# The end of the second layer: the last two quotients reordered and halved, and query tiles turned in other steps

**Profiler page.** The page is one execution under the profiler, slowest core; times in us unless marked ns, Lnnn a source line. Parts: engine busy times, 40 slices in busy tenths (PEclk is TensorE's granted clock), DMA queues, the critical chain, the costliest instruction groups (busy, mean ns, idle before and its releaser), DMA issues.

```text
span 643.8 us, 9969 instructions
## 1 busy us (share of the span) xinstructions
PE 629.6 (98%) x3574; PEld 511.4 (79%) x3575; DVE 386.7 (60%) x596; ACT 353.1 (55%) x715; POOL 360.0 (56%) x296
## 2 busy tenths in 40 slices
PE   8998899999999999999999999999999999999996
PEld 4776678888888888888888887888888888888885
DVE  4787742222242222242222269999889889988885
ACT  4886832222232222232222368887787777887774
POOL 3555644444444444444444456777777777677763
PEclk9999999999999999999999999999999999999999
DMA  9999995000000000000000050000010000100001
GB/s 243 194 229 254 257 369 226 0 1 0 0 1 0 0 0 0 0 0 0 0 0 0 21 208 0 2 2 0 1 66 2 0 1 2 66 1 0 1 1 66
DMA packets 56180, 35.59 MB, mean 55 GB/s; under 512 B 38225, under 2 KB 47441, under 8 KB 55633
## 3 DMA queue, kind: packets, MB, share of 16 engines
q1 hardware_dynamic: 56144, 35.13, 19.1%
HBM read 31.98 MB, written 3.15 MB: 55 GB/s over the span
## 4 chain that ended last, share of the span: by engine, by line
PE 88%; DVE 5%; DMA 3%; ACT 1%; issue 1%; POOL 1%; DVEq 0%; ACTq 0%; POOLq 0%
PE psum L1042 16%; PE psum L1044 16%; PE psum L1043 16%; PE psum L1118 6%; PE psum L1120 6%; PE psum L1119 6%; PE psum L1015 5%; PE psum L1017 5%; PE psum L1016 5%; DMA arena<-in_q 3%; PE psum L1003 2%; PE psum L957 1%; PE psum L978 1%; PE psum L987 1%; POOL w_in L465 1%
## 5 line engine op out<-in xcount | busy, mean ns | idle before, releaser
L1042 PE MATMUL psum<-xh,w_in 128*128 128x512 f32 (+1 forms) x480 | 187.4, 390 | 0.8 <-POOL w_in L465 0.8
L1044 PE MATMUL psum<-xh,w_in 128*128 128x512 f32 (+1 forms) x480 | 186.8, 389 | 0.0
L1043 PE MATMUL psum<-xl,w_in 128*128 128x512 f32 (+1 forms) x480 | 186.8, 389 | 0.0
L465 POOL TENSOR_TENSOR w_o<-raw,w_o 128x512 fp32r<-128x512 f32 x84 | 108.7, 1294 | 117.4 <-ACT w_o L610 84.8
L820 DVE TENSOR_TENSOR arena<-psum,arena 128x512 f32<-128x512 f32 x36 | 24.9, 691 | 189.8 <-PE psum L1044 189.8
L465 POOL TENSOR_TENSOR w_in<-raw,w_in 128x1024 fp32r<-128x1024 f32 x36 | 86.3, 2397 | 72.0 <-ACT w_in L571 72.0
L1042 PEld LDWEIGHTS psum<-xh,w_in 128*128 128x128 f32 x480 | 90.1, 188 | 20.4 <-POOL w_in L465 1.2
L1044 PEld LDWEIGHTS psum<-xh,w_in 128*128 128x128 f32 x480 | 90.1, 188 | 19.0
L1043 PEld LDWEIGHTS psum<-xl,w_in 128*128 128x128 f32 x480 | 90.1, 188 | 18.5
L610 ACT CAST w_o<-raw 128x512 fp32r (+1 forms) x36 | 22.4, 624 | 125.8 <-PE psum L1017 125.8
L528 POOL TENSOR_TENSOR arena<-arena 128x512 f32<-128x512 f32 x48 | 62.3, 1298 | 44.0 <-ACT arena L683 44.0
(11 more groups left out here) (81 smaller groups left out, 998.9 us busy)
## 6 DMA issues: line engine op xcount, KB each, us to landing
arena<-in_v SPq DMA_DIRECT2D x24, 192.0 KB, 5.2
arena<-in_moe_w_in SPq DMA_DIRECT2D x1, 4096.0 KB, 16.7
raw<-in_moe_w_gate SPq DMA_DIRECT2D x3, 1024.0 KB, 8.3
raw<-in_moe_w_val SPq DMA_DIRECT2D x3, 1024.0 KB, 7.6
raw<-in_moe_w_out SPq DMA_DIRECT2D x1, 3072.0 KB, 11.1
out<-raw SPq DMA_DIRECT2D x12, 256.0 KB, 2.2
arena<-in_q SPq DMA_DIRECT2D x4, 512.0 KB, 5.9
raw<-in_moe_w_out SPq DMA_DIRECT2D x4, 512.0 KB, 5.9
```

What stands on the lines that cost most here:

```text
L465: nc.gpsimd.tensor_tensor(dst[LO], src, dst[HI].bitcast(F32), ALU.subtract).then_inc(lo_done, 1)
L1042: mm(bank, wh, xh[:, m, tok], start=(m == 0), stop=False)
L1043: mm(bank, wh, xl[:, m, tok], start=False, stop=False)
L1044: last = mm(bank, wl, xh[:, m, tok], start=False, stop=(m == KT - 1))
```

**Timings so far.**

| what | before |
|---|---|
| device time, median of 3 | 645.59 us (644.86 to 646.23) |
| profiled execution's own time | 645.53 us |
| its span | 643.8 us |
| PE busy | 629.6 us (98%) |
| DVE busy | 386.7 us (60%) |
| ACT busy | 353.1 us (55%) |
| POOL busy | 360.0 us (56%) |
| mean granted TensorE clock, share of full speed | 1.0 |

**Computes.**

```python
def _moe2_ref(x, w_in, w_out, a, b):
    h = x @ w_in                       # x: 1536 x 512, w_in: 512 x 2048
    h2 = h * h
    h3 = h2 * h
    P = a[0] + a[1] * h + a[2] * h2 + a[3] * h3
    Q = 1.0 + np.abs(b[0]) * np.abs(h) + np.abs(b[1]) * h2
    g = P / (Q + 1e-06)
    return (g @ w_out).astype(np.float32)   # w_out: 2048 x 512

def reference(**kwargs):
    # q, k, v: 2 batches x 8 heads x 768 positions x 64
    attn_out = _attn_ref(**attn_kwargs)
    x = np.ascontiguousarray(attn_out.transpose(0, 2, 1, 3)).reshape(B * S, H * D)
    x = _moe_ref(x=x, **moe_kwargs)
    return _moe2_ref(x=x, **moe2_kwargs)
```

**Change tried.** For the second layer's tile 46, the last but one, VectorE computes the fraction before the numerator of tile 47 rather than after it; ScalarE, ahead of the reciprocal of tile 47, writes the high part; VectorE writes the low part after the numerator. The quotient of tile 47 is computed in two halves of 256 tokens, each with its own high and low part, and TensorE waits for the second half's before the third of the four token groups. In attention, query tile 3 is turned in steps 6 and 8 instead of 8 and 9, and tile 4 in steps 9 and 10 instead of 10 and 13; the order in which the tiles are loaded, and the buffers they use, follow from the order of turning.

```diff
--- before.py
+++ after.py
@@ -248,7 +248,7 @@
         N2 = NBLK * FT2
         LAG = 3
         K_STEPS = [3, 4, 5, 6, 7, 8]
-        Q_STEPS = {2: (1, 2), 3: (8, 9), 4: (10, 13), 5: (15, 16)}
+        Q_STEPS = {2: (1, 2), 3: (6, 8), 4: (9, 10), 5: (15, 16)}
 
         WEIGHTS_BEHIND = [13, 15, 18, 20]
 
@@ -696,6 +696,11 @@
                 nc.scalar.activation(r_bank(m), tmp[:, 0, u], ACT.Exp, bias=float(np.log(LN_SCALE)),
                                      scale=-1.0).then_inc(r_ready, 1)
 
+            def high_part(m):
+                act.wait_ge(g_ready, m + 1)
+                act.wait_ge(w_o_free, N1 + m + 1)
+                nc.scalar.mul(hid[:, m % 2, HI], r_bank(m), -1.0).then_inc(hid2_hi, 1)
+
             def y2_out(b):
                 if b >= 2:
                     act.wait_ge(out_done[b % 2], 16 * NT * (b // 2))
@@ -736,6 +741,7 @@
                     first_reciprocal(m - 1)
                 cut_high2_out(m - 2)
                 if m == N2:
+                    high_part(m - 2)
                     first_reciprocal(m - 1)
             y2_out(NBLK - 1)
 
@@ -874,35 +880,52 @@
                 nc.vector.scalar_tensor_tensor(out=p, in0=p, scalar=coef[:, 1:2], in1=h, op0=ALU.add,
                                                op1=ALU.mult).then_inc(p3_ready, 1)
 
-            def quotient(m):
+            def fraction(m, n, at=slice(0, TOKENS)):
                 u = m % 2
-                d, p, r = tmp[:, 1, u], tmp[:, 2, u], r_bank(m)
+                d, p, r = tmp[:, 1, u, at], tmp[:, 2, u, at], r_bank(m)[:, at]
                 dve.wait_ge(r_ready, m + 1)
                 nc.vector.scalar_tensor_tensor(out=d, in0=d, scalar=Q0, in1=r, op0=ALU.add,
                                                op1=ALU.mult).then_inc(e_ready, 1)
-                dve.wait_ge(e_ready, m + 1)
+                dve.wait_ge(e_ready, n + 1)
                 nc.vector.scalar_tensor_tensor(out=r, in0=d, scalar=-2.0, in1=r, op0=ALU.add,
                                                op1=ALU.mult).then_inc(f_ready, 1)
-                dve.wait_ge(f_ready, m + 1)
+                dve.wait_ge(f_ready, n + 1)
                 dve.wait_ge(p3_ready, m + 1)
                 nc.vector.scalar_tensor_tensor(out=r, in0=p, scalar=coef[:, 0:1], in1=r, op0=ALU.add,
                                                op1=ALU.mult).then_inc(g_ready, 1)
-                dve.wait_ge(g_ready, m + 1)
+
+            def high_part(m, n, at=slice(0, TOKENS)):
+                dve.wait_ge(g_ready, n + 1)
                 dve.wait_ge(w_o_free, N1 + m + 1)
-                nc.vector.tensor_scalar(hid[:, u, HI], r, -1.0, None, ALU.mult).then_inc(hid2_hi, 1)
-                dve.wait_ge(hid2_hi, m + 1)
-                nc.vector.scalar_tensor_tensor(out=hid[:, u, LO], in0=r, scalar=-1.0,
-                                               in1=hid[:, u, HI].bitcast(F32), op0=ALU.mult,
+                nc.vector.tensor_scalar(hid[:, m % 2, HI, at], r_bank(m)[:, at], -1.0, None,
+                                        ALU.mult).then_inc(hid2_hi, 1)
+
+            def low_part(m, n, at=slice(0, TOKENS)):
+                dve.wait_ge(hid2_hi, n + 1)
+                nc.vector.scalar_tensor_tensor(out=hid[:, m % 2, LO, at], in0=r_bank(m)[:, at], scalar=-1.0,
+                                               in1=hid[:, m % 2, HI, at].bitcast(F32), op0=ALU.mult,
                                                op1=ALU.subtract).then_inc(hid2_ready, 1)
+
+            def quotient(m):
+                fraction(m, m)
+                high_part(m, m)
+                low_part(m, m)
 
             numerator(0)
             numerator(1)
             quotient(0)
             y1_low(NBLK - 1)
-            for m in range(2, N2):
+            for m in range(2, N2 - 1):
                 numerator(m)
                 quotient(m - 1)
-            quotient(N2 - 1)
+            fraction(N2 - 2, N2 - 2)
+            numerator(N2 - 1)
+            low_part(N2 - 2, N2 - 2)
+            for i in range(2):
+                half = slice(i * (TOKENS // 2), (i + 1) * (TOKENS // 2))
+                fraction(N2 - 1, N2 - 1 + i, half)
+                high_part(N2 - 1, N2 - 1 + i, half)
+                low_part(N2 - 1, N2 - 1 + i, half)
 
         @block.tensor
         def _(pe):
@@ -1109,6 +1132,8 @@
                 pe.wait_ge(w_o_lo, N1 + m + 1)
                 pe.wait_ge(hid2_ready, m + 1)
                 for t in range(NT):
+                    if m == N2 - 1 and t == NT // 2:
+                        pe.wait_ge(hid2_ready, m + 2)
                     if m == 0:
                         pe.wait_ge(y1l_copied, KT * (NBLK - 1) + t + 1)
                     elif first:
```

**Forecast.** The prediction took TensorE to bound the kernel nearly throughout, short of work only where it waits. It summed 1.3 us at the end and 1.2 us in attention to 2.5 us, so 643.1 us, range 642.1 to 644.6.

**After the run.** Change in run time: -0.33%.

| what | before | after |
|---|---|---|
| device time, median of 9 runs each | 645.80 us (644.86 to 648.42) | 643.59 us (642.78 to 644.99) |
| ratio after / before, 95% interval | | 0.9967 (0.9956 to 0.9978) |
| profiled execution, own time / span | 645.53 / 643.8 us | 644.27 / 642.2 us |
| first matmul of the first layer starts | 78.25 us | 78.54 us |
| from the start of the last into-hidden matmul to the end of the span | 16.66 us | 14.79 us |

The kernel is 0.33% faster by the medians, 2.2 us. The last two lines divide the spans of the two profiled executions: up to the last into-hidden matmul (627.14 us before, 627.41 after) the changed kernel is 0.27 us behind, and from there to the end it is 1.87 us ahead. (The spans are given to 0.1 us.

A forecast was written before the change was run, and what follows sets the result against it.

The forecast's parts named there:

- 1.3 us at the end: End of the second layer: kernel ends 1.3 us earlier, with six matmuls, not twelve, behind the last quotient.
- 1.2 us in attention: Attention: earlier turning removes waits of 1.7 us; net 1.2 us after the costs of moved turn and load.
- idle 0.40 us: VectorE, tile 46: idle before the numerator of tile 47; the fraction can fill it.
- the last quotient then starts about 0.9 us earlier: End: tile 46's low part ends about 1.0 us earlier, so tile 47's quotient starts about 0.9 us earlier.
- no sooner: End: the last quotient, in halves, ends near 637.6, no sooner than before.
- the ten half operations: Last quotient in halves: estimated 0.45 us an operation, ending 4.6 us after its start.
- six matmuls behind them, not twelve: Behind the last quotient: six matmuls taking 1.4 us instead of twelve taking 2.8.
- 0.42 us twice for ScalarE's copy: Attention: TensorE waits 0.42 us twice for a query half turned one step before its scores; earlier turning removes both.
- 0.84 us for the last query tile: Attention: TensorE waits 0.84 us for the tile loaded only after tile 4's buffer comes free; earlier turning removes it.
- 0.5 us for the turn and the load that move to earlier steps: Attention costs: about 0.2 us net for a turn moved to step 6, perhaps 0.3 us for tile 3 needed sooner.
- if what follows attention moves with it: Condition on attention's net 1.2 us: what follows attention must move earlier with it.
- from a light step to a full one: Attention: a turn moves from a light step to step 6, already full, costing about 0.2 us net.

**Why the total was right and its two halves were not.**

The main cause of the measured 0.33% (645.80 to 643.59 us) is the end of the second layer, and it is shown: with the end changed alone the kernel took 643.65 us against 645.23 (ratio 0.9964, 0.9948 to 0.9980), with the query steps changed alone 645.30 against 645.23 (0.9993, 0.9980 to 1.0007). The forecast was 643.1 us, made of 1.3 us at the end and 1.2 us in attention. The total came out within its range, and that is partly luck: the end gave about 0.5 us more than forecast and attention 1.2 us less, and the two errors partly cancel.

**The end: 1.3 us forecast, 1.8 to 1.9 us measured; right mechanism, one term too small.** From the last into-hidden matmul to the end of the span it takes 14.79 us instead of 16.66. Putting the fraction of the last but one tile into VectorE's idle 0.40 us and giving its high part to ScalarE is worth 1.26 us by itself (15.40 us with only that changed), halving the last quotient 0.5 to 0.6 us (16.04 us with only that changed). The step of the forecast that was mis-sized is "the last quotient then starts about 0.9 us earlier": it starts 1.28 us earlier (632.87 less the 0.27 us by which this trace runs late, against 633.88). The idle 0.40 us and the high part's 0.72 us make 1.12, and the forecast, which allowed 0.9, names no cost for the difference. Handing the high part to ScalarE costs nothing: it is written from 631.09 to 631.68 us, while VectorE is at the numerator until 632.29. The other 0.16 us come from overlap. Where two VectorE operations do not depend on each other, the second starts before the first has ended: the fraction starts 0.61 us after the start of the low part ahead of it (628.11, 628.72), where dependent 0.69 us operations start about 0.72 us apart (627.39, 628.11 for a high part and its low part in the same trace). The new order has four such places in this chain (0.61 to 0.67 us apart) where the old one had two. So the last quotient's second half ends 0.4 us sooner than the whole one did before, and not "no sooner", as the forecast had it. The other terms held: 4.55 us for the ten half operations (forecast 4.6), and six matmuls behind them, not twelve, which is 1.27 us from the first start to the last instead of 2.59: 1.32 us less, where the forecast had 1.4.

**Attention: 1.2 us forecast, none measured.** The forecast subtracted the waits that TensorE showed, 0.42 us twice for ScalarE's copy and 0.84 us for the last query tile, and added 0.5 us for the turn and the load that move to earlier steps. The first two waits did go. What failed is the step from "the tile's buffer comes free earlier" to "the tile is there earlier", and with it the condition "if what follows attention moves with it". In three places the time went into other waits:

- The last query tile was issued 2.4 us earlier (53.7 us instead of 56.1) and landed at the same time, 61.6 us, because it now took 7.9 us instead of 5.5. A megabyte of gate weights had been issued 3.0 us ahead of it (50.68 us), and a value window just before it. With those weights issued after the tile, it landed in 4.7 us and the wait was gone: shown. The Trainium skill, in "DMA: Bandwidth & Descriptors", section "Queues, rings and completion order", says that each DMA engine consumes the descriptors of one queue in ring order; these landings agree with that.
- Turning query tile 3 two steps earlier put its load ahead of a key tile's, which then took 6.7 us instead of 5.5 and made TensorE wait 0.98 us at step 7 (1.55 us with the end as before, 0.41 us with the gate weights loaded later). The key tile landed at 38.0 to 38.3 us in all three; what differs is when TensorE came to it. With tile 3 left in its old steps this wait was gone: shown. A smaller one, for tile 3 itself at step 8, stays with the old steps (0.22 to 0.44 us).
- The turn taken out of step 13 had been filling a wait: VectorE copies the value sums of the second batch just before, in step 12 (1.25 us), and is late with the transposed probabilities. Without the turn TensorE waits 1.01 us. A wait of 0.74 to 1.01 us is there in all four traces in which that turn was moved. From one product with the probabilities to the next TensorE takes 3.63 us there in the kernel after, and 3.62 us in a trace with the old steps (the halved quotient alone), where the turn stands in between and the wait is only 0.28 us: taking the turn out gave nothing. In the kernel before it is 4.05 us, with another wait of 0.42 us whose cause the trace doesn't name. The forecast, which moved the turn from a light step to a full one for 0.2 us net, had looked at the load of the steps and not at this wait.

Behind the first two stands the load traffic: the DMA engines' busy share is 0.94, 1.00 and 1.23 in the three stretches of 3 us between 50 and 59 us of the trace after, and 1.13, 1.06 and 0.72 in the trace before. The start of attention varies by chance by 1.8 us between traces (the turn of step 1 at 21.27 to 23.09 us), yet with the old query steps the first layer begins at 78.09 to 78.55 us in four traces, and in the trace that was a microsecond early there the wait for the last tile was 1.39 us: early steps wait for their loads. Loading the gate weights later freed the last tile and, as far as the landings tell, made TensorE wait 2.99 us for a value window, after which the granted clock fell to 0.50; the kernel took 645.95 us against 645.79 (1.0007). So in that trace removing one of these waits moved it to another load.

What stays open: whether the new query steps are worth a few tenths of a microsecond either way. The interval of the run with them alone holds 1.3 us faster to 0.5 us slower, so it doesn't rule out the forecast's 1.2 us by itself; but with the end changed the kernel is as fast without them (0.9964 of before) as with them (0.9967), and in no trace with new steps does the first layer start more than 0.7 us earlier than in the trace before (77.58 to 78.54 us against 78.25, and 80.63 with the gate weights later). Nor do the runs tell how much of the loss with the gate weights later is the wait and how much the clock in the executions that weren't profiled. An order of the weights' load that holds up neither the last tile nor the value windows was not tried.

**What to carry to other kernels.**

Issuing a load earlier need not remove the wait for it: read the time from issue to landing and what was issued ahead of it, and if that time grows by what the issue gained (here 2.4 us), the traffic is the bound. Before moving work out of a step, see what the engine would wait for there without it; work that fills a wait is free. At the very end of a kernel it is otherwise, each microsecond counts in full: let idle time take work that is ready, give a step to an idle engine, and halve the last chain so that less work stands behind its end, even if the chain itself gets longer (here 4.55 us for 3.65, against 1.32 us less behind it).

**What the runs showed that I had not expected.**

- Half an operation costs more than half: 0.42 us for 256 columns against 0.69 for 512 on VectorE, with one operand in PSUM or one there and one in SBUF, so by these two sizes about 0.15 us of each is fixed (2 x 0.42 - 0.69). The Trainium skill, "VectorE: DVE Perf Modes", section "The TRN2 errata", gives (N + 151) / 0.96 ns for an fp32 addition of two tensors, which would be 424 and 691 ns; the traces agree. The operations that read a coefficient from SBUF and another operand from PSUM take more, 0.49 and 0.76 us.
- With the first gate weights loaded two steps later, a single idle stretch of 2.99 us of TensorE in a long busy period was followed by the granted clock at 1.2 GHz (0.50 of full speed) for 72 to 74 us, and partly in the microsecond on either side. Around the waits of 1.39, 1.49 and 1.55 us in the attention of other traces the granted clock stays at 1.00.
- At the end of the kernel the first 128x512 matmul after a wait takes 0.47 to 0.50 us by the trace and not 0.39, and the next one starts 0.30 to 0.34 us after it and not 0.23, so that each of these waits costs TensorE about 0.1 us beyond its length.
